# One level of a chunked linear attention: one wide product per head, or one small product per pair of blocks

**Trace summary.** One profiled execution on the slowest core, in us unless ns is written; L12 is line 12 of the kernel. 1 busy time (PEld: TensorE's weight loads), 2 busy tenths in 40 slices (PEclk: granted clock), 3 DMA queues, 4 the chain that ended last, 5 costly groups with the idle time before them and its releaser, 6 DMA issues.

```text
span 977.0 us, 19021 instructions
## 1 busy us (share of the span) xinstructions
PE 941.2 (96%) x8048; PEld 856.3 (88%) x8048; DVE 563.5 (58%) x745; ACT 305.8 (31%) x508; POOL 251.0 (26%) x209
## 2 busy tenths in 40 slices
PE   3979989999999999999999999999999999999998
PEld 3656889999999999999999999998888888888887
DVE  4976877878777878787868774354222222222221
ACT  0314333333323242424242424354222222222222
POOL 0680534444444435353535220000000000000000
PEclk9979999999999999999999999999999999999999
DMA  9967343434242524251515210253010010100000
GB/s 296 340 190 238 80 134 96 125 96 125 93 128 77 144 80 140 74 147 61 161 59 161 73 35 18 61 174 107 0 42 24 28 38 10 56 1 33 1 33 32
DMA packets 62308, 93.04 MB, mean 95 GB/s; under 512 B 7896, under 2 KB 48431, under 8 KB 62095
## 3 DMA queue, kind: packets, MB, share of 16 engines
q1 hardware_dynamic: 59230, 88.16, 29.6%
q10 hardware_dynamic: 2992, 3.67, 1.3%
HBM read 76.07 MB, written 11.01 MB: 89 GB/s over the span
## 4 chain that ended last, share of the span: by engine, by line
PE 83%; DVE 9%; issue 3%; DMA 2%; ACT 1%; POOL 1%; SPq 0%; ACTq 0%; DVEq 0%
PE ps_acc L1052 10%; PE ps_acc L1053 9%; PE ps_acc L1054 9%; PE ps_h L1054 9%; PE ps_h L1052 9%; PE ps_h L1053 9%; PE ps_lv L1080 8%; PE ps_lv L1053 3%; PE ps_lv L1054 3%; PE ps_lv L1052 3%; PE ps_h L1196 3%; PE ps_acc L1116 2%; PE ps_acc L1124 2%; DVE r_sb L787 2%; DVE k_sb L787 2%
## 5 line engine op out<-in xcount | busy, mean ns | idle before, releaser
L523 POOL TENSOR_TENSOR tok_a<-tok_a 128x384 f32<-128x384 f32 x126 | 158.0, 1280 | 254.7 <-DMA tok_a<-in_k 254.7
L566 ACT ACTIVATE g_hi<-gated 128x512 fp32r<-128x512 f32 x144 | 90.8, 631 | 417.6 <-DVE gated L956 297.4
L1052 PE MATMUL ps_acc<-g_hi,w_out_hi 128*128 128x256 f32 x576 | 171.4, 298 | 0.7 <-DVE g_lo L964 0.7
L1053 PE MATMUL ps_acc<-g_hi,w_out_lo 128*128 128x256 f32 x576 | 162.8, 283 | 0.0
L1054 PE MATMUL ps_acc<-g_lo,w_out_hi 128*128 128x256 f32 x576 | 162.4, 282 | 0.0
L1052 PE MATMUL ps_h<-x_hi,w_in_hi 128*128 128x256 f32 x576 | 162.2, 282 | 0.0
L1053 PE MATMUL ps_h<-x_hi,w_in_lo 128*128 128x256 f32 x576 | 162.0, 281 | 0.0
L1054 PE MATMUL ps_h<-x_lo,w_in_hi 128*128 128x256 f32 x576 | 161.8, 281 | 0.0
L1034 DVE TENSOR_TENSOR gated<-gated,ps_lv 128x512 f32<-128x512 f32 x48 | 33.1, 689 | 186.1 <-PE ps_lv L1054 186.1
L964 DVE TENSOR_TENSOR g_lo<-gated,g_hi 128x512 fp32r<-128x512 f32 x96 | 81.8, 852 | 88.4 <-ACT g_hi L566 88.4
L1052 PEld LDWEIGHTS ps_acc<-g_hi,w_out_hi 128*128 128x128 f32 x576 | 109.4, 190 | 7.0 <-issue 2.0
(11 more groups left out here) (87 smaller groups left out, 1568.2 us busy)
## 6 DMA issues: line engine op xcount, KB each, us to landing
tok_a<-in_r SPq DMA_DIRECT2D x21, 768.0 KB, 4.4
tok_a<-in_w SPq DMA_DIRECT2D x21, 384.0 KB, 4.8
v_sb<-in_v SPq DMA_DIRECT2D x12, 384.0 KB, 3.5
x_scratch<-x_out SPq DMA_DIRECT2D x12, 384.0 KB, 4.2
x_in<-x_scratch SPq DMA_DIRECT2D x6, 768.0 KB, 5.6
tok_a<-in_k SPq DMA_DIRECT2D x22, 192.0 KB, 5.1
w3T_sb<-in_w3T SPq DMA_DIRECT2D x2, 2048.0 KB, 14.3
out<-x_out SPq DMA_DIRECT2D x5, 768.0 KB, 4.0
```

The lines of the kernel that those rows point to most:

```text
L523: return nc.gpsimd.tensor_tensor(dst, x, y, ALU.mult)
L566: return nc.scalar.activation(dst, src, ACT.Copy, **scale)
L1052: nc.tensor.matmul(psum, hi, moving_hi, start=start, stop=False)
L1053: nc.tensor.matmul(psum, lo, moving_hi, start=False, stop=False)
```

**Starting point.**

| what | before |
|---|---|
| median of 3 runs | 975.94 us (975.62 to 976.23) |
| profiled execution, its own time | 978.81 us |
| profiled execution, span | 977.0 us |
| TensorE matmul (PE) busy | 941.2 us, 96% |
| TensorE weight load (PEld) busy | 856.3 us, 88% |
| VectorE (DVE) busy | 563.5 us, 58% |
| ScalarE (ACT) busy | 305.8 us, 31% |
| granted TensorE clock, mean | 0.991 |

**Computes.**

```python
# r, k, v, w: (4, 8, 768, 48); u: (8, 48)
for t in range(S):
    kt, vt, rt, wt = (k[:, :, t], v[:, :, t], r[:, :, t], w[:, :, t])
    cur = np.einsum('bhd,bhe->bhde', u[None] * kt, vt)
    y[:, :, t] = np.einsum('bhd,bhde->bhe', rt, state + cur)
    state = wt[:, :, :, None] * state + np.einsum('bhd,bhe->bhde', kt, vt)
# x = y by token, (3072, 384); w_in (384, 2048), w_out (2048, 384)
h = x @ w_in
x = (h * np.clip(h + 3.0, 0.0, 6.0) / 6.0) @ w_out
# w1, w2 (384, 1024), w3 (1024, 1024), w_out2 (1024, 384)
out = ((x @ w1) * (x @ w2)) @ w3 @ w_out2
```

**Modification.** At block size 32 (level index 3), each of the 16 products becomes two: one for each pair of blocks in the chunk. Its weights are the 32 columns of k of the first block, its moving operand the 32 columns of r of the second, and its result goes to the rows and columns where the wide product had put that pair's block. The other levels and the copies behind them are not touched. Within a level both pairs of a head follow one another, then come those of the next head.

```diff
+APART = 3
...
                         for h in range(2):
                             rows = slice(h * HB, h * HB + D)
                             first = (c * PAIRS + a) * C // 2
+                            if step == APART:
+                                for s0 in range(0, C, 2 * size):
+                                    at_col, s = first + s0 // 2, cols.start + s0
+                                    last = nc.tensor.matmul(
+                                        psum[s0:s0 + size, h, at_col:at_col + size],
+                                        k_g[rows, s:s + size], r_g[rows, s + size:s + 2 * size],
+                                        start=True, stop=True, skip_group_check=True)
+                                continue
                             last = nc.tensor.matmul(
                                 psum[0:count, h, first:first + C // 2]
                                 .rearrange("s (n l) -> s n l", l=size),
                                 k_g[rows, cols.start:cols.start + count],
                                 halves(r_g[rows, cols], size)[:, :, 1, :], start=True, stop=True)
```

**Effect.** The edit saved 0.88% of the run time.

The change made the kernel faster: 967.68 us (966.25 to 968.75, 4 runs) against 976.09 us before (975.62 to 977.3, 4 runs beside them), a ratio of 0.9912 with a 95% interval of 0.989 to 0.9935. The forecast was 980.5 us with a range of 971.0 to 985.0; the time lies outside it, on the other side.

A forecast was written before the change was run, and what follows sets the result against it. TensorE was taken to bound the kernel, busy 941.2 of 977.0 us; twelve bursts at 0.42 us more each gave +5.0 us, +4.6 us with most of the first group's share hidden: 980.5 us, range 971.0 to 985.0.

The forecast's parts named there:

- What bounds the kernel: Whole kernel: TensorE, busy 941.2 of 977.0 us, so whatever a burst of level products gains or loses moves the end.
- The first group: First group of tokens: the next burst's 0.57 us wait for VectorE hides most of its share, +4.6 us instead of +5.0.
- Time goes with the weight columns: Bursts of level products: 96 against 64 weight columns differ by 0.42 us, 13 ns per instruction for 32 columns.
- The step that failed: Changed burst at block size 32: its 32-column instructions take no less than 26 ns, the shortest spacing in the cited rows.
- the floor: Changed burst: 64 instructions at 26 ns plus 0.24 us for its ends, 1.92 us, 0.42 us more than before.
- The other side: Changed burst: no floor, 64 x 13 ns + 0.24 us = 1.08 us, 5.0 us saved over twelve bursts; faster given 0.25.

**Why the prediction was wrong.**

- **What bounds the kernel: right.** The forecast said that TensorE bounds it and that what a burst (the matmuls of one level of one group of tokens) at block size 32 gains or loses moves the end. Eleven such bursts, all but that of the first group, moved it by 0.81 us each, 8.9 us in sum, and the medians fell from 976.09 to 967.68 us, 8.4 us.
- **The first group: right in its mechanism.** The forecast said that in the first group of tokens the wait for VectorE hides most of the time that a burst loses. The burst gained time, and the same wait took it up: it grew from 0.57 to 1.39 us and the next burst began at 36.40 us where it had begun at 36.35.
- **Time goes with the weight columns: right.** It read 13 ns per instruction for 32 columns from the bursts of 96 and 64 columns (1.50 and 1.08 us). With 64 weight columns in each small product instead of 32, and nothing else changed but the rows of the result that go with them, the burst took 1.06 us instead of 0.69.
- **The step that failed: "an instruction doesn't get shorter than the 26 ns of the 64-column burst".** This was taken from the smallest product in the trace and not from anything that showed a floor; the same rows fitted a time that follows the columns just as well. The 26 ns (30 ns from start to start, by the single records) were moreover a mean: in the trace before the change the matmuls of that burst start in pairs, 6 to 7 ns apart, each pair 58 to 59 ns after the one before, so that trace already spoke against a floor on the distance of two starts. The trace after the change has 64 matmul starts in a burst, 9.0 ns apart on average. With both pairs of blocks of a head written to the same PSUM partitions they were 16.3 ns apart on average, so the mean falls below 26 ns also without the second gain that is named below. In place of the 1.92 us that the floor gave for a burst (1.90 us with the rounded 26 ns), it took 0.69 us. The Trainium skill, "TensorE: Matmul & The Clock Gate", section "Back-to-back issue gap", names an issue floor of about 25 ns for 1 to 64 moving columns. As a least distance from one start to the next it disagrees with the starts of this case (6 to 7 ns single, 9.0 and 16.3 ns on average), and the measurement decides.
- **The other side was named but too small.** It had time following the columns, 13 ns per instruction, 1.08 us per burst and 971 us in all. It had not seen the second gain: the two products that now stand for one head write to partitions 0 to 31 and 64 to 95, and such products run side by side. With all sizes kept and only this taken away (both written to partitions 0 to 31), which leaves the second one's result out of the output, the burst took 1.15 us instead of 0.69, and the kernel 0.9953 of the time before, where the change takes 0.9912.

**The main cause of the measured outcome.** The burst at block size 32 takes TensorE 0.69 us instead of 1.50 us. 0.35 us of this come from products that load and stream fewer useless columns (1.50 to 1.15 us, by the run in which both products of a head write to the same partitions), and 0.46 us from products whose results lie in different partitions running side by side (1.15 to 0.69 us, by the same run against the change). That this second gain needs the place of the result is shown; that it lies in the columns of the array, and not in the writing to PSUM, is argued: the two were never changed apart. With 64 weight columns instead of 32 and the results still apart the burst took 1.06 us, though no more columns were streamed. This speaks for the weight loads, but the result had 64 rows instead of 32 as well. The order of the products has no part in it: with the loop over the two heads inside that over the pairs of blocks the burst took 0.69 us as well. The Trainium skill, same page, section "The mechanism", has the array divided into tiles of 32 rows by 32 columns, each of which can hold its own weights and compute its own slice of the output, so that work in different tiles overlaps. The drop from 16.3 to 9.0 ns with the place of the result alone agrees.

**What to carry to other kernels.**

A block-diagonal set of small products that was made as one wide product is worth trying apart when the profile shows the wide one's time going with its weight columns: twice the instructions took less than half the time here, for blocks of 32 at one level. The other block sizes were not taken apart in any run. Place the results at PSUM partitions 0 and 64; with both at partition 0 more than half of the gain was lost. And do not take the shortest spacing in a trace for a floor: extend the line through the sizes that are there, and give the point beyond it a real chance. A spacing that is worked out from the length of a burst is a mean, so look at single starts before it is called the time of one instruction.

**What the runs showed of the hardware.**

- Starts of fp32 matmul instructions can be 9.0 ns apart on average over 64 of them, each with its own load of 32 weight columns, at a granted clock of 1.00 of 2.4 GHz in that stretch. Single starts are 6 to 7 ns apart inside a pair (before) or a four (after).
- Where the results of all products of a level begin at the same partition, the mean spacing follows the weight columns, 0.40 ns each (54.2, 42.7 and 30.1 ns at 124, 96 and 64, with 64 moving columns). With the results of two small products at partitions 0 and 64 it was shorter by a factor of 1.8 at 32 weight columns (16.3 to 9.0 ns, all else equal) and of 2.1 at 64 (30.1 to 14.4 ns, where the moving columns fell from 64 to 32 as well). Whether the loads of the two heads, which lie in different rows, overlap one another as well is open: no run had both heads in the same rows. If they do, a load costs about twice 0.40 ns per column: a pair of matmuls follows the one before it by 85 ns at 96 weight columns and by 58 to 59 ns at 64, 0.83 ns per column, and the single loads last 161 and 134 ns, 0.84 ns per column.
- The moving columns count as well: with 32 weight columns and the results apart, 64 moving columns gave 14.0 ns where 32 gave 9.0 ns.
